# Attention and two MoE layers in one kernel: values loaded once per batch in full rows instead of once per pair of heads

## What was changed

Values are loaded for a whole batch of four pairs. The coarse values go into one buffer of 16 KB per partition in two halves (`vq`, each partition's piece is a run of four rows, 8 KB); the windows go into `vwin0` for even batches and `vwin1` (with `vlast` for the ninth window) for odd batches, with rows of 2 KB. `vq` and `vwin1` lie where the second expert's weights go later. The windows of batch b + 1 are loaded in four portions over four steps, the windows of batch 0 all at once at the start, ahead of the fourth pair's q and k. The first expert's quarters move to steps 4, 5, 8 and 9, and both second halves of the second expert's weights are issued in the expert layer. GpSimd adds the coarse values of two pairs and one half of the rows in one operation instead of two operations for one pair; it does two of these in step 1.

```diff
-        vwin = put("vwin", [NKW, 3, NJ, 2 * D])
-        vq = [put("vq0", [KD, 2, FACTOR, 2 * D])]
+        vwin0 = put("vwin0", [NKW, NJ, DM])
+        vq = at("vq", [KD, 2, FACTOR, DM], F32, LOW + SLOTB)
+        vwin1 = at("vwin1", [NKW, NJ - 1, DM], F32, LOW + SLOTB + SLOTB // 2)
+        vlast = put("vlast", [NKW, 1, DM])
...
-        QUARTER_AT = (4, 7, 10, 13)
+        QUARTER_AT = (4, 5, 8, 9)
+        VPARTS = [[(0, 1), (1, 1)], [(2, 2)], [(4, 2)], [(6, 2), (8, 1)]]
...
-            def load_v(g):
-                b, p = divmod(g, NP_)
-                cols = slice(p * 2 * D, (p + 1) * 2 * D)
-                for j in (0, NJ - 1):
-                    sp.dma_start(vwin[:, g % 3, j, :], vtok[b, WIN[j]:WIN[j] + NKW, cols])\
-                        .then_inc(s_vw[g % 3], 16)
-                mid = vtok[b, WIN[1]:WIN[1] + NKW, cols]
-                mid = bass.AP(tensor=mid.tensor, offset=mid.offset, ap=[[DM, NKW], [QB * DM, NJ - 2], [1, 2 * D]])
-                sp.dma_start(vwin[:, g % 3, 1:NJ - 1, :], mid).then_inc(s_vw[g % 3], 16)
-            def load_vq(g):
-                b, p = divmod(g, NP_)
-                for c in range(2):
-                    rows = vtok[b, c * KD * FACTOR:(c + 1) * KD * FACTOR, p * 2 * D:(p + 1) * 2 * D]
-                    sp.dma_start(vq[g % 2][:, c, :, :], rows.rearrange("(p r) n -> p r n", r=FACTOR))\
-                        .then_inc(s_vq[g % 2], 16)
+            def load_v(b, part):
+                for j, n in VPARTS[part]:
+                    src = vtok[b, WIN[j]:WIN[j] + NKW, :]
+                    src = bass.AP(tensor=src.tensor, offset=src.offset, ap=[[DM, NKW], [QB * DM, n], [1, DM]])
+                    sp.dma_start(windows(b, j, n), src).then_inc(s_vw[b % 2], 16)
+            def load_vq(b, c):
+                rows = vtok[b, c * KD * FACTOR:(c + 1) * KD * FACTOR, :]
+                sp.dma_start(vq[:, c, :, :], rows.rearrange("(p r) n -> p r n", r=FACTOR)).then_inc(s_vq[c], 16)
...
             load_qk(2)
-            load_vq(0)
-            load_v(0)
+            load_vq(0, 0)
+            load_vq(0, 1)
+            for part in range(NP_):
+                load_v(0, part)
             for s in range(NPAIR):
                 sp.wait_ge(s_score, 2 * (s + 1))
                 if s == 0:
                     sp.wait_ge(s_down0, 1)
                 if s + 3 < NPAIR:
                     load_qk(s + 3)
-                if s == 0:
-                    load_vq(1)
-                if s < 2:
-                    load_v(s + 1)
-                if 2 <= s:
-                    sp.wait_ge(s_vp, s - 1)
-                    load_vq(s)
-                if s >= 4:
-                    sp.wait_ge(s_o6, s - 3)
-                    load_v(s - 1)
                 if s in QUARTER_AT:
                     load_quarter(*divmod(QUARTER_AT.index(s), 4))
+                if s >= NP_ - 1 and s - (NP_ - 1) < NP_ * (B - 1):
+                    b, part = divmod(s - (NP_ - 1), NP_)
+                    if b >= 1 and part == 0:
+                        sp.wait_ge(s_o6, NP_ * b)
+                    load_v(b + 1, part)
+                if s % NP_ >= NP_ - 2 and s // NP_ + 1 < B:
+                    sp.wait_ge(s_vp, s + 1)
+                    load_vq(s // NP_ + 1, s % NP_ - (NP_ - 2))
+            sp.wait_ge(s_vp, NPAIR)
             load_quarter(1, 0)
-            sp.wait_ge(s_o6, NPAIR - 3)
-            load_v(NPAIR - 1)
             load_quarter(1, 1)
             sp.wait_ge(s_wfirst[1], 32)
-            load_quarter(1, 2)
...
                 if t == 1:
+                    load_quarter(1, 2)
                     load_quarter(1, 3)
...
-            def pool_v(g):
-
-                gp.wait_ge(s_vq[g % 2], 32 * (g // 2 + 1))
-                if g >= 2:
-                    gp.wait_ge(s_dv, g - 1)
-                v4 = vq[g % 2]
-                gp.tensor_tensor(vpool[:, g % 2, 0], v4[:, 0, 0:2, :], v4[:, 0, 2:4, :], ALU.add)
-                gp.tensor_tensor(vpool[:, g % 2, 1], v4[:, 1, 0:2, :], v4[:, 1, 2:4, :], ALU.add).then_inc(s_vp, 1)
+            def pool_v(n):
+
+                b, half, c = n // NP_, n // 2 % 2, n % 2
+                gp.wait_ge(s_vq[c], 16 * (b + 1))
+                if n >= 2:
+                    gp.wait_ge(s_dv, n - 1)
+                v4 = vq[:, c, :, half * 4 * D:(half + 1) * 4 * D]
+                gp.tensor_tensor(vpool[:, n % 2], v4[:, 0:2, :], v4[:, 2:4, :], ALU.add).then_inc(s_vp, 1)
...
                 if s == 1:
                     normalise(s - 1)
-                if 0 <= s - 1 and s < 8:
-                    pool_v(s - 1)
+                    pool_v(0)
+                    pool_v(1)
+                if 2 <= s < NPAIR:
+                    pool_v(s)
```

More of the change, by code:

```diff
@@ L159, in build @@
         squares = put("squares", [NQ, 2, DM])
-        vq.append(put("vq1", [KD, 2, FACTOR, 2 * D]))
+        vlast = put("vlast", [NKW, 1, DM])
+        qd = put("qd", [P, 3, SD])
         put = packer(LOW + 3 * SLOTB, MISC)
@@ L165, in build @@
         od_sb = put("od_sb", [P, 2, SD])
-        qd = put("qd", [P, 3, SD])
-        vd = put("vd", [KD, 3, 2, 2 * D])
-        vpool = put("vpool", [KD, 2, 2, 2, 2 * D])
+        vd = put("vd", [KD, 2, 2, 4 * D])
+        vpool = put("vpool", [KD, 2, 2, 4 * D])
         put = packer(LOW + 3 * SLOTB, MISC)
@@ L266, in build @@
         s_qk = [sem(f"s_qk{i}") for i in range(3)]
-        s_vw = [sem(f"s_vw{i}") for i in range(3)]
+        s_vw = [sem(f"s_vw{i}") for i in range(2)]
         s_pool_tmp = sem("s_pool_tmp")
@@ L398, in build, with windows @@
         SCATTER_AT = {9: (0, 0), 10: (0, 1), 11: (0, 2), 12: (0, 3), 13: (1, 0), 14: (1, 1), 15: (1, 2)}
-        QUARTER_AT = (4, 7, 10, 13)
+        QUARTER_AT = (4, 5, 8, 9)
+        VPARTS = [[(0, 1), (1, 1)], [(2, 2)], [(4, 2)], [(6, 2), (8, 1)]]
+        def windows(b, j, n):
+            if b % 2 == 0:
+                return vwin0[:, j:j + n, :]
+            return vwin1[:, j:j + n, :] if j < NJ - 1 else vlast[:]
         DRAIN = NPAIR - LAG
@@ L674, in _ @@
                     normalise(s - 1)
-                if s >= 8 and 0 <= s - 1 < NPAIR:
-                    pool_v(s - 1)
                 if s + 2 < NPAIR:
@@ L982, in outputs @@
                 pe.wait_ge(s_c2, g + 1)
-                pe.wait_ge(s_dv, g + 1)
-                pe.wait_ge(s_vw[g % 3], 48 * (g // 3 + 1))
+                b, p = divmod(g, NP_)
+                pe.wait_ge(s_dv, 2 * (g // 2) + 2)
+                pe.wait_ge(s_vw[b % 2], 16 * sum(map(len, VPARTS)) * (b // 2 + 1))
                 if g:
@@ L989, in outputs @@
                         h = slice(i * D, (i + 1) * D)
-                        pe.matmul(OA[h, OD_AT:OD_AT + SD], vd[0:KD, g % 3, kc, h], pdT[:, g % 2, kc, i, :],
+                        pe.matmul(OA[h, OD_AT:OD_AT + SD], vd[0:KD, g // 2 % 2, kc, g % 2 * 2 * D + i * D:g % 2 * 2 * D + (i + 1) * D], pdT[:, g % 2, kc, i, :],
                                   start=(kc == 0), stop=(kc == 1))
@@ L995, in outputs @@
                         dst = OA[h, j * QB:(j + 1) * QB] if j < NST else OB_[h, (j - NST) * QB:(j - NST + 1) * QB]
-                        m = pe.matmul(dst, vwin[:, g % 3, j, h], pT[:, g % 2, i, j * QB:(j + 1) * QB],
+                        m = pe.matmul(dst, windows(b, j, 1)[:, 0, p * 2 * D + i * D:p * 2 * D + (i + 1) * D], pT[:, g % 2, i, j * QB:(j + 1) * QB],
                                       start=True, stop=True)
@@ L1619, in softmax, with add_v @@
                                   .broadcast_to([P, 2, NST, NKW]), ALU.subtract).then_inc(s_sub, 1)
[L1621 to L1626, removed]
+            def add_v(n):
+                m, c = n // 2, n % 2
+                dve.wait_ge(s_vp, n + 1)
+                if m >= 2 and c == 0:
+                    dve.wait_ge(s_o6, 2 * (m - 1))
+                dve.tensor_tensor(vd[:, m % 2, c], vpool[:, n % 2, 0], vpool[:, n % 2, 1], ALU.add)\
                     .then_inc(s_dv, 1)
@@ L1642, in sums @@
                 if 2 < g < NPAIR - 1:
-                    add_v(g - 1)
+                    add_v(g)
                 dve.wait_ge(s_exp, g + 1)
@@ L1648, in sums @@
                 dve.reciprocal(r, r).then_inc(s_rs, 1)
+                if g == 1:
+                    add_v(0)
                 if g in (1, 2):
-                    add_v(g - 1)
+                    add_v(g)
             def add_down(g):
@@ L1760, in _ @@
                     sums(s - 1)
-                    add_v(s - 2)
+                    add_v(s - 1)
                 if s >= 8 and (s - 8) % NP_ == 0 and (s - 8) // NP_ < B - 1:
@@ L1767, in _ @@
                     sums(s - 1)
-                if s == NPAIR + 1:
-                    add_v(s - 2)
                 if s == NPAIR + 2:
```

## The computation

```python
def _attn_ref(q, k, v):                      # q, k, v: (4, 8, 576, 64)
    # coarse attention: q, k, v averaged over groups of 4 positions, 144 x 144 scores
    q_d = q.reshape(B, H, Sd, 4, D).mean(axis=3)      # the same for k_d, v_d
    out_up = np.repeat(sm_attn(q_d, k_d, v_d), 4, axis=2)
    # local attention: |i - j| < 4 only
    scores = np.where(np.abs(pos[:, None] - pos[None, :]) < 4, scale * q @ k.T, -1e9)
    return out_up + softmax(scores) @ v

x = attn_out.transpose(0, 2, 1, 3).reshape(2304, 512)
# _moe_ref: each token goes to the one of 8 experts with the largest cosine logit
out[mask] = gate_w[mask, None] * (np.maximum(x[mask] @ w1[e], 0.0) @ w2[e])
# _moe2_ref: a dense layer
h = x @ w_in
return np.maximum(0.01 * h, h) @ w_out                # 512 -> 2048 -> 512
```

## Baseline

| | before |
|---|---|
| median of 3 executions | 857.71 us (856.85 to 858.33) |
| the profiled execution, its own time | 864.15 us |
| the profiled execution, span | 862.4 us |
| TensorE (PE) busy | 842.5 us, 98% |
| VectorE, ScalarE, GpSimd busy | 64%, 59%, 23% |
| granted TensorE clock, mean | 0.995 |
| DMA packets, bytes | 78148, 96.62 MB |
| packets under 512 B, under 2 KB, under 8 KB | 37896, 57208, 73984 |

### Its profile

The page is one execution under the profiler, slowest core; times in us unless marked ns, Lnnn a source line. Parts: engine busy times, 40 slices in busy tenths (PEclk is TensorE's granted clock), DMA queues, the critical chain, the costliest instruction groups (busy, mean ns, idle before and its releaser), DMA issues.

```text
span 862.4 us, 16121 instructions
## 1 busy us (share of the span) xinstructions
PE 842.5 (98%) x5813; PEld 722.7 (84%) x5816; DVE 548.3 (64%) x800; ACT 508.0 (59%) x911; POOL 201.0 (23%) x279
## 2 busy tenths in 40 slices
PE   6998999999999999999999999999999999999998
PEld 3787778788888888888888999998999999999997
DVE  6778777999999999999986563233243233234222
ACT  4788787889888988898895542223223223223222
POOL 7677765741001032420001002002002001001000
PEclk9999999999999999999999999999999999999999
DMA  9599887367487376521103102202201200300001
GB/s 226 172 219 216 232 242 258 137 213 289 169 312 266 113 261 197 168 81 39 38 25 72 14 2 76 35 1 73 37 0 56 49 5 36 64 9 15 23 1 37
DMA packets 78148, 96.62 MB, mean 112 GB/s; under 512 B 37896, under 2 KB 57208, under 8 KB 73984
## 3 DMA queue, kind: packets, MB, share of 16 engines
q1 hardware_dynamic: 68032, 47.89, 21.9%
q0 software_dynamic: 9872, 47.53, 15.7%
q10 hardware_dynamic: 176, 0.31, 0.1%
HBM read 72.97 MB, written 18.81 MB: 106 GB/s over the span
## 4 chain that ended last, share of the span: by engine, by line
PE 84%; POOL 7%; issue 3%; SPq 2%; DVE 2%; DMA 2%; ACT 1%; POOLq 0%; DVEq 0%; ACTq 0%
PE banks L1099 77%; PE banks L1161 2%; POOL pin L612 2%; PE banks L1106 1%; DMA vwin<-in_vtok 1%; PE banks L1081 1%; POOL vpool L620 1%; POOL vpool L621 1%; POOL pool_a L600 1%; SPq L446 1%; POOL pool_a L603 1%; DVE elo L1857 1%; SPq L456 1%; POOL qd L601 1%; DMA kb<-in_kT 0%
## 5 line engine op out<-in xcount | busy, mean ns | idle before, releaser
L1857 DVE TENSOR_TENSOR elo<-wslot,ehi 128x1024 fp32r<-128x1024 f32 x196 | 237.5, 1227 | 18.7 <-ACT ehi L1410 12.0
L1410 ACT ACTIVATE ehi<-wslot 128x1024 fp32r (+1 forms) x196 | 205.9, 1059 | 18.6 <-PE banks L1099 17.7
L1958 DVE SCALAR_TENSOR_TENSOR fg<-fraw 128x384 f32<-128x384 f32 x96 | 53.6, 558 | 212.1 <-ACT fraw L1534 211.6
L1534 ACT ACTIVATE fraw<-banks 128x384 f32<-128x384 f32 x96 | 47.2, 492 | 227.5 <-PE banks L1099 227.5
L1099 PE MATMUL banks<-zhi,winhi 128*128 (+1 forms) x384 | 129.6, 338 | 0.2 <-DVE winlo L1875 0.2
L1099 PE MATMUL banks<-zhi,winlo 128*128 (+1 forms) x384 | 129.5, 337 | 0.0
L1099 PE MATMUL banks<-zlo,winhi 128*128 (+1 forms) x384 | 129.0, 336 | 0.0
L1099 PE MATMUL banks<-wouthi,flo 128*128 128x512 f32 x288 | 114.0, 396 | 0.0
L1099 PE MATMUL banks<-woutlo,fhi 128*128 128x512 f32 x288 | 113.7, 395 | 0.0
L1099 PE MATMUL banks<-wouthi,fhi 128*128 128x512 f32 x288 | 112.1, 389 | 0.5 <-issue 0.3
L833 POOL DMA_INDIRECT out_x<-o_sb,row_tok x15 | 14.7, 978 | 311.6 <-ACT o_sb L1525 308.6
(11 more groups left out here) (239 smaller groups left out, 1444.3 us busy)
## 6 DMA issues: line engine op xcount, KB each, us to landing
wslot<-in_w POOLq DMA_DIRECT2D x24, 1024.0 KB, 7.1
wslot<-in_w SPq DMA_DIRECT2D x8, 1024.0 KB, 6.1
xr<-xs SPq DMA_DIRECT2D x25, 272.0 KB, 3.3
ys<-y_sb SPq DMA_DIRECT2D x25, 256.0 KB, 2.6
qb<-in_qT SPq DMA_DIRECT2D x16, 288.0 KB, 5.1
vq<-in_vtok SPq DMA_DIRECT2D x32, 144.0 KB
kb<-in_kT SPq DMA_DIRECT2D x15, 288.0 KB, 8.3
vwin<-in_vtok SPq DMA_DIRECT2D x16, 245.0 KB
```

Of the source, the lines that this page charges most:

```text
L1410: act.activation(ehi[:, ring_at(k), :], wslot[:, chunk_cols(offs[dt], matrix, half, c)], ACT.Copy).then_inc(s_ehi, 1)
L1534: act.activation(fraw[:, f % 2, :], banks[:, f % 2, 0:TB], ACT.Copy).then_inc(s_fhev, 1)
L1857: dve.tensor_tensor(elo[:, ring_at(k), :], wslot[:, chunk_cols(offs[dt], matrix, half, c)], ehi[:, ring_at(k), :].bitcast(F32), ALU.subtra ...
L1958: dve.scalar_tensor_tensor(out=fg[:, f % 2, :], in0=fraw[:, f % 2, :], scalar=0.01, in1=fraw[:, f % 2, :], op0=ALU.mult, op1=ALU.max).then ...
```

## On the chip

Change in run time: +2.4%.

The changed kernel takes 878.74 us (median of 4 executions, 876.59 to 883.82), the kernel before 858.02 us (856.85 to 862.28): 20.7 us longer, a ratio of 1.0241 with a 95% interval of 1.0185 to 1.0297. The forecast was 855.9 us with a range up to 859.8 us. So the kernel is longer beyond the noise; whether by more than 2% the interval leaves open.

The account below looks back on a forecast made before the run. Beyond the first 131 us TensorE is fed by weights, so only attention can move: -3.7 + 1.7 + 0.4 = -1.6 us takes 857.7 to about 856.1 us, with less starving elsewhere 855.9 us; range 852.5 to 859.8 us.

Parts of the forecast that it names:

- with full rows the same values should take roughly half the DMA time: Loads of values in attention: full rows instead of mostly 512-byte pieces were to take roughly half the DMA time.
- busy engines moved little: Attention slices where DMA engines are 8 to 9 tenths busy yet move little, explained by most packets being 512-byte pieces.
- the price of the start, 1 to 3 us: Start: fourth pair's q and k behind about 2 MB more of batch 0 values; delay 1 to 3 us, likeliest 1.7.
- The slip: The start's delay was to stay to the end, since TensorE is full afterwards.
- GpSimd's second portion: Start: GpSimd adds two portions instead of one before the second pair is normalised; one costs 1.40 us, 0.4 us counted.
- The expected gain, 3.7 us: Attention: about 3.3 us of TensorE's 3.5 us idle time back, and perhaps 0.4 us in the last steps.
- The gaps of 1.43, 0.38 and 1.69 us: TensorE idle in attention: 1.43 us for late coarse values, 0.38 us for windows, 1.69 us before the turned rows.
- the 2.65 us in which GpSimd stood still: Start: GpSimd idle before adding up the fourth pair, read as waiting for the load of its q and k.
- a late scatter: Reading of TensorE's 1.69 us idle before the turned rows: a scatter late in a full queue.
- strongest counter-case: Start: batch 0 values delay the fourth pair 5 us, TensorE idle at lower clock, 2 us return; 861 us. Slower overall: 0.21.

## Looking back

### Why the prediction was wrong

The forecast was 1.8 us less; measured were 20.7 us more. The main cause: the change asks for four times as many bytes of values before the first outputs, and at the start of each later batch for all of its windows at once, while its long rows do not make these loads faster. In the traces 12.0 us are lost at the start and 9.5 us where the second batch begins, which is nearly all of the 21.2 us by which the spans differ.

**The step that failed first: "with full rows the same values should take roughly half the DMA time".** They take nearly the same. Over the whole kernel the queue that holds all of these loads has 25% fewer packets and 176.2 us of DMA time of 16 engines instead of 178.8 us, less than two traces of one kernel differ by. With the order of the changed kernel's loads mended, pieces of 512 bytes and rows of 2 and 8 KB took 874.97 and 874.15 us. What limits these loads is that they write only the first 70 or 72 partitions. With long rows the DMA moved 191 to 212 GB/s while fully busy; with the same loads widened to 128 partitions it moved 388 to 411 GB/s, and 1.8 times the bytes landed sooner. The page "SBUF — State Buffer" of the Trainium skill, section "Door 1: The DMA port swizzle (why `[64,N]` ≈ `[32,N]`)", says that partitions 0 to 63 reach only 8 of the 16 ports and gives 218 GB/s as their limit, half of that of all 128. The trace agrees in the factor of two, with 191 to 212 GB/s for 70 and 72 partitions against 388 to 411. The page's limit is for partitions 0 to 63 and it has no row for 70 or 72; the trace shows these near it. That busy engines moved little was read as a sign of short pieces, with the words that most packets are pieces of 512 bytes. By the page of the profile before they are not: 19,312 of 78,148 packets have 512 bytes to 2 KB, and 37,896 are shorter still. It was a sign of few partitions. The trace before can't tell the two apart, since the q and k loads, which write 128 partitions, also have the longer pieces (288 KB in 128 rows, 2.3 KB each). The trace of the changed kernel can. From 3 to 8 us it is mostly the first pairs' q and k that land, from 8 to 20 us nearly all is values, in pieces of 2 and 8 KB. The DMA is fully busy in both stretches, and moves 349 and 203 GB/s (the last number):

```profile
3.00:8.00 5.00, 4.59 (x64) 2.40 (x61) 2.96 (x7) 2.13 (x4) 4.42 (x16) 1.00 1.07 349
8.00:20.00 12.00, 7.09 (x133) 4.04 (x132) 10.13 (x17) 5.89 (x18) 4.57 (x14) 0.93 0.98 203
```

**The step that failed most: the price of the start, 1 to 3 us.** It was seen that 2 MB would stand ahead of the fourth pair's q and k, but they were priced at a rate that the faster rows were to bring. At the 203 GB/s that the DMA moves from 8 to 20 us, the additional 1.85 MB (2.47 instead of 0.62 MB) cost 9.1 us. In the traces GpSimd begins with that pair at 24.89 us instead of 13.60 us, 11.3 us later, and the third pair's turning begins 12.7 us later. That it is these bytes was shown by adding them to the kernel before: with 1.9 MB of unused values at the start and nothing else changed it took 871.94 us, 13.2 us more. The slip stayed to the end there, as the prediction had it: the third turning was 14.4 us late and the last pair 15.5 us. In the other direction, with the windows of the first batch moved behind the q and k of two more pairs the changed kernel took 873.95 us, 4.8 us less. The order alone can't give it all back: with all values behind the fourth pair's q and k TensorE starts as early as before, and then waits 4.40 us for the windows, since the first pair's outputs need those of the whole batch. GpSimd's second portion, counted with 0.4 us, was near that: the second pair's normalising begins 3.76 us after the first's where it was 3.12 us, 0.6 us more. It is part of the 1.4 us that are lost between the first and the second turning; the first turning at half the clock (1.92 us instead of 1.07) is the rest.

**What the prediction did not have at all: when a whole batch is due.** Before, a pair's values were issued two steps before they were used. Now the last portion of a batch's windows is issued one step before the whole batch is due. It was issued at 55.89 us, TensorE waited 3.33 us for it until 66.41 us, and in the 14 us behind that the granted clock was 0.64 and 0.62, between its levels of 1.2 and 2.4 GHz. One step took 14.84 us instead of 7.20 us. Moving the first expert's weights back to their old steps did not help (883.11 us; the last window still late by 2.39 us, and 4.28 us lost at the next batch). Having each batch complete one step earlier, with the weights in the steps between, took these waits away: 868.40 us (with the first batch's windows moved as above, so against 873.95 us), and 866.05 us when the coarse values no longer hold up the queue with their wait for GpSimd. The earlier deadline and the other places of the weights were not tried one without the other. The quarters in neighbouring steps are harmful by themselves: put into the kernel before, they made it 865.83 us, 8.3 us more. So the parts don't simply add up; they share one queue that has little room.

**The expected gain, 3.7 us, wasn't there.** The gaps of 1.43, 0.38 and 1.69 us were read from one execution that took 864.15 us, where the timed ones took 857.7 us. That difference was on the page and in the table and was not used. A second trace of the same kernel, 857.12 us, has only 1.17 us of those 3.5 us. Of the 7.0 us between the two traces, 4.2 us had arisen by the fourth pair, before any of these gaps, beginning with the 2.65 us in which GpSimd stood still. The largest gap, 1.69 us, was read as a late scatter; it lies between two matmuls of one unrolled loop, with no wait for a semaphore between them, so it can't be that. The trace points to the loading of instructions instead. A packet of 16 KB of the instruction queue (q8) ran from 88.46 to 89.58 us, and TensorE went on 1.43 us after its end; in the second trace one ran from 81.54 to 82.62 us, and TensorE went on 1.47 us after its end, at 84.09 us. No run changed the instructions' loading, so this stays a reading of traces.

**The direction of the strongest counter-case was right, its size wasn't.** It had the fourth pair 5 us late with the lower clock meanwhile, and 861 us. The mechanism and the clock are what the trace shows (0.50 from 22 to 29 us, after TensorE had nothing to do), but the delay was 11.3 us, and the second loss was missing.

**Still open.** With the start mended (values of the first batch in two halves) and the batches complete early, the kernel takes 864.89 us, still 6 us more than before; with the first batch written to 128 partitions 863.72 us. Which of the later loads make up the rest was not separated. Nor is an earlier start worth its full length in these versions: the halves begin the third turning 7.2 us earlier (31.05 instead of 38.21 us) and make the kernel only 1.2 us shorter (864.89 instead of 866.05 us). So the 12 us of the start are what the traces of the two kernels show, not what mending the start alone gives back. None of the versions beats the kernel before; the only change to that kernel meant as a gain, its first values behind the fourth pair's q and k, measured the same (859.27 us, ratio 1.0013).

### What to carry to other kernels

Look at which partitions a load writes before making its rows longer: here a load to 70 partitions moved half as much in the same time as one to 128, and long rows brought nothing. When loads are gathered into larger ones, list for each the first use of any part of it and the bytes that stand ahead of it in the queue, above all at the start, and price them at the rate that the same buffers show in the trace. And if the profiled execution is longer than the timed ones by more than the gain that is read from it, take a second trace before counting its gaps.

### What the runs showed of the hardware

- Loads to 70 and 72 partitions moved 191 to 212 GB/s with rows of 2 KB and runs of 8 KB, at a busy share of 0.96 to 1.00 (158 to 191 GB/s in the second trace); to 128 partitions 388 to 411 GB/s. Cutting them into 64 partitions and the rest changed nothing (203 to 208 GB/s).
- A wait of 3.33 us of TensorE, in the middle of dense work, was followed by 14 us at a granted clock of 0.64 and 0.62; the wait of 3.88 us in the second trace by 7 us at 0.50. In the second trace of the kernel before, with waits of up to 1.55 us, the clock was 1.00 in every stretch up to 106 us. Elsewhere waits hardly longer were followed by less: 0.82 behind one of 1.52 us, 0.56 behind one of 1.90 us, 0.50 behind one of 2.02 us. The page "TensorE: Matmul & The Clock Gate" of the Trainium skill, section "Part 1: The HAM clock gate (the "warmup" mystery)", says that an idle engine falls back to 1.2 GHz; the trace of the changed kernel agrees, with 0.50 from 22 to 29 us, where TensorE was busy for 0.10 us.
- In attention (from 15 us on) TensorE stands still for 0.73 to 1.90 us in 22 places of the 18 traces where the profile names no semaphore as the cause. In 21 of the 22 it goes on 1.28 to 1.67 us after the end of a packet of the instruction queue (q8, 16 KB, 0.9 to 1.8 us long); in the last, 2.16 us after it. Such packets come every 4 to 16 us, and most leave no gap of that size. That the loading of instructions holds TensorE up in these places is what this points to; no run tried it. This row of the second trace of the kernel before, for 81.5 to 81.6 us, shows the one before the gap at 84.09 us; none is there between 79.6 and 81.1 or between 82.6 and 85.6 us.

```profile
q8 instruction: 1, 0.02, 67.4%
```
